# Sending the softmax denominators through DRAM instead of through TensorE

## The edit

The inverses of a group's sums ([128 queries, 2 steps x 2 heads]) are written to DRAM, value by value, so that queries lie side by side there, and read back twice, once for each head, repeated over 64 partitions. The widening, the side transposes and the eviction of the sides are gone. The product with the values now alternates between two PSUM banks, the sides between four buffers, and the normalisation has a lag of four groups instead of three. The raw loads are cut in four parts of columns, those of the values in parts of blocks, and they are issued between the stores and loads of the inverses. At the end of the attention some of TensorE's work changes place, and it waits for the last normalised group only before the first product that uses the bank.

```diff
+    OUT_RING = 2
+    SIDES_RING = 4
...
+    RAW_PARTS = [(i * QK // 4, (i + 1) * QK // 4) for i in range(4)]
+    RAW_LANDED, V_LANDED = 16 * len(RAW_PARTS), 16 * 7
     unit = lambda n: divmod(n, HEAD_PAIRS)
 
-    D_LAG, T_LAG, S_LAG, V_LAG, X_LAG = 2, 2, 4, 4, 6
+    D_LAG, T_LAG, V_LAG, X_LAG = 2, 2, 4, 8
...
-        inverse = attn("inverse", [P, 2, 2, P], F32)
-        sides = attn("sides", [P, 2, 2 * P], F32)
+        sides = attn("sides", [P, 4, 2 * P], F32)
         neg_max = attn("neg_max", [P, PROBS_RING, 2], F32)
         total = attn("total", [P, PROBS_RING, 2], F32)
         unused = attn("unused", [P, 2], F32)
-        denominator = attn("denominator", [P, 2, 2, 2], F32)
+        denominator = attn("denominator", [P, 4, 2, 2], F32)
+        kept_inverse = nc.dram_tensor("kept_inverse", (GROUPS, 2, 2, P), F32, kind="Internal").ap()
...
+        def out_bank(k):
+            return 6 + k // 2 % OUT_RING
+
         def out_at(k, h, lo, hi):
-            return psum[h * DH:(h + 1) * DH, 6, lo * HALF:hi * HALF]
-
-        def outs_at():
-            return psum[:, 6, 0:2 * P]
-
-        def sides_at(lo, hi):
-            return psum[:, 7, lo:hi]
+            return psum[h * DH:(h + 1) * DH, out_bank(k), lo * HALF:hi * HALF]
+
+        def outs_at(k):
+            return psum[:, out_bank(k), 0:2 * P]
...
-                sp.dma_start(raw[n % 2][:, :], qk[b, pair, :, :]).then_inc(raw_loaded[n % 2], 16)
+                for lo, hi in RAW_PARTS:
+                    sp.dma_start(raw[n % 2][:, lo:hi], qk[b, pair, :, lo:hi]).then_inc(raw_loaded[n % 2], 16)
 
             def load_values(n):
                 if n > 1:
                     sp.wait_ge(out_ready, NB // 2 * (n - 1))
                 b, pair = unit(n)
-                sp.dma_start(values[n % 2][:, :, :], v[b, pair, :, :].rearrange("p (n d) -> p n d", n=NB)
-                             ).then_inc(v_loaded[n % 2], 16)
-                for lo, hi in ((0, HALF), (HALF, TAIL)):
-                    sp.dma_start(half_values[n % 2][lo:hi, :, :],
-                                 v_halves[b, pair, lo:hi, :].rearrange("p (n d) -> p n d", n=2 * NB)
-                                 ).then_inc(v_loaded[n % 2], 16)
+                blocks = v[b, pair, :, :].rearrange("p (n d) -> p n d", n=NB)
+                halves = v_halves[b, pair, :, :].rearrange("p (n d) -> p n d", n=2 * NB)
+                for lo in range(0, NB, NB // 2):
+                    part = slice(lo, lo + NB // 2)
+                    sp.dma_start(values[n % 2][:, part, :], blocks[:, part, :]).then_inc(v_loaded[n % 2], 16)
+                sp.dma_start(half_values[n % 2][HALF:TAIL, :, :], halves[HALF:TAIL, :, :]).then_inc(v_loaded[n % 2], 16)
+                for lo in range(0, 2 * NB, NB // 2):
+                    part = slice(lo, lo + NB // 2)
+                    sp.dma_start(half_values[n % 2][0:HALF, part, :], halves[0:HALF, part, :]).then_inc(v_loaded[n % 2], 16)
+
+            def inverse_out(g):
+                sp.wait_ge(inverted, g + 1)
+                sp.dma_start(kept_inverse[g, :, :, :].rearrange("k h q -> q (k h)"),
+                             denominator[:, g % SIDES_RING, :, :].rearrange("p k h -> p (k h)"),
+                             allow_slow_non_contiguous=True
+                             ).then_inc(inverse_stored[g % 2], 16)
+
+            def inverse_in(g):
+                sp.wait_ge(inverse_stored[g % 2], 16 * (g // 2) + 16)
+                if g >= SIDES_RING:
+                    sp.wait_ge(x_copied, g - SIDES_RING + 1)
+                for h in range(2):
+                    rows = kept_inverse[g, :, h, :]
+                    sp.dma_start(sides[h * DH:(h + 1) * DH, g % SIDES_RING, :].rearrange("p (k q) -> p k q", k=2),
+                                 rows.unsqueeze(0).to_broadcast([DH, 2, P])).then_inc(sides_loaded[g % SIDES_RING], 16)
...
-            sp.wait_ge(keys_loaded[1], 16)
             load_values(0)
             load_raw(1)
             load_values(1)
-            for n in range(2, UNITS):
-                load_raw(n)
-                if n in (2, 3):
-                    load_up(0, n - 2)
-                elif n in (4, 5):
-                    load_down(0, n - 4)
-                load_values(n)
+            for g in range(GROUPS):
+                if g:
+                    inverse_in(g - 1)
+                inverse_out(g)
+                for n in range(2, UNITS):
+                    if g == NB // 2 * n - 4:
+                        load_raw(n)
+                        if n in (2, 3):
+                            load_up(0, n - 2)
+                        elif n in (4, 5):
+                            load_down(0, n - 4)
+                    if g == NB // 2 * n - 2:
+                        load_values(n)
+            inverse_in(GROUPS - 1)
...
-            def widen(it, k):
-                g = groups(it, k)
-                pool.wait_ge(inverted, g + 1)
-                if due(g - 1):
-                    pool.wait_ge(sides_ready, g - 1)
-                pool.sem_inc(widen_begun, 1)
-                pool.tensor_copy(inverse[:, group_slot(k), :, :].rearrange("p k (h d) -> p (k h) d", h=2),
-                                 denominator[:, group_slot(k), :, :].rearrange("p k h -> p (k h)").unsqueeze(2)
-                                 .to_broadcast([P, 4, DH])).then_inc(widened, 1)
...
-            def sides_to_sbuf(it, k):
-                g = groups(it, k)
-                act.wait_ge(sides_ready, g + 1)
-                if due(g - 1):
-                    act.wait_ge(x_copied, g - 1)
-                act.activation(sides[:, group_slot(k), :], sides_at(0, 2 * P), ACT.Copy).then_inc(sides_copied, 1)
...
+                    if n == 2:
+                        act.wait_ge(up_ready, 4 * n)
...
             def denominators(it, k):
                 g = groups(it, k)
                 dve.wait_ge(exps_ready, 4 * g + 4)
-                if due(g - 1):
-                    dve.wait_ge(widened, g - 1)
-                dve.tensor_scalar(denominator[:, group_slot(k), :, :], total[:, ring(k):ring(k) + 2, :], 1e-9, None, op0=ALU.add,
+                if due(g - SIDES_RING + 1):
+                    dve.wait_ge(inverse_stored[g % 2], 16 * (g // 2 - SIDES_RING // 2) + 16)
+                dve.tensor_scalar(denominator[:, g % SIDES_RING, :, :], total[:, ring(k):ring(k) + 2, :], 1e-9, None, op0=ALU.add,
                                   op1=ALU.add, accum_out=unused[:, 0:1]).then_inc(denominators_ready, 1)
 
             def invert(it, k):
-                dve.wait_ge(denominators_ready, groups(it, k) + 1)
-                dve.reciprocal(denominator[:, group_slot(k), :, :], denominator[:, group_slot(k), :, :]).then_inc(inverted, 1)
+                g = groups(it, k)
+                dve.wait_ge(denominators_ready, g + 1)
+                dve.reciprocal(denominator[:, g % SIDES_RING, :, :], denominator[:, g % SIDES_RING, :, :]).then_inc(inverted, 1)
...
             def normalise(it, k):
-                dve.wait_ge(out_ready, groups(it, k) + 1)
+                g = groups(it, k)
+                dve.wait_ge(out_ready, g + 1)
+                dve.wait_ge(sides_loaded[g % SIDES_RING], 32 * (g // SIDES_RING) + 32)
                 flat = x_all[:, :, :].rearrange("p j t -> p (j t)")
                 b, pair = unit(2 * (it + k // BODY) + PAIR(k))
                 at = pair * TOKENS + b * SEQ + BLOCK(k) * P
-                dve.tensor_tensor(flat[:, at:at + 2 * P], outs_at(), sides[:, group_slot(k), :], ALU.mult).then_inc(x_copied, 1)
+                dve.tensor_tensor(flat[:, at:at + 2 * P], outs_at(k), sides[:, g % SIDES_RING, :], ALU.mult).then_inc(x_copied, 1)
...
-            normalise(HEAD_PAIRS, -6)
             denominators(HEAD_PAIRS, -2)
             invert(HEAD_PAIRS, -2)
+            normalise(HEAD_PAIRS, -8)
             transposed_to_sbuf(HEAD_PAIRS, -1)
+            normalise(HEAD_PAIRS, -6)
             normalise(HEAD_PAIRS, -4)
             normalise(HEAD_PAIRS, -2)
...
-                    pe.wait_ge(raw_loaded[b], 16 * (it + b))
+                    pe.wait_ge(raw_loaded[b], RAW_LANDED * (it + b))
...
-            def side_transposes(it, k):
-                g = groups(it, k)
-                pe.wait_ge(widened, g + 1)
-                if due(g):
-                    pe.wait_ge(sides_copied, g)
-                for j in range(2):
-                    last = pe.transpose(sides_at(j * P, (j + 1) * P), inverse[:, group_slot(k), j, :], identity[:, :])
-                last.then_inc(sides_ready, 1)
-
             def values_product(it, k):
                 b, i, g = PAIR(k), BLOCK(k), groups(it, k)
                 pe.wait_ge(T_copied[0], g + 1)
                 pe.wait_ge(T_copied[1], g + 1)
-                pe.wait_ge(sides_copied, g + 1)
-                if due(g):
-                    pe.wait_ge(x_copied, g)
+                if due(g - OUT_RING + 1):
+                    pe.wait_ge(x_copied, g - OUT_RING + 1)
                 if i == 0:
```

(29 more changed lines are left out.)

## The program it belongs to

```python
scores = scale * np.matmul(q, k.transpose(0, 1, 3, 2))
keep = is_sink | in_window            # 4 sinks, window of 128
scores = np.where(keep, scores, -1000000000.0)
scores = scores - np.max(scores, axis=-1, keepdims=True)
a = np.exp(scores)
a = a / (np.sum(a, axis=-1, keepdims=True) + 1e-09)
attn_out = np.matmul(a, v)
x = attn_out.transpose(0, 2, 1, 3).reshape(B * S, H * D)   # 1536 x 512
h = x @ w_in; x = (h * np.clip(h + 3.0, 0.0, 6.0) / 6.0) @ w_out       # 512 -> 2048 -> 512
h = x @ w_in2; out = (h * (1.0 / (1.0 + np.exp(-1.702 * h)))) @ w_out2
```

## Baseline

| | |
|---|---|
| time, median of 3 runs | 603.73 us (601.25 to 605.15) |
| the profiled execution's own time | 603.27 us |
| its span | 601.2 us |
| TensorE busy | 588.9 us, 98% |
| VectorE busy | 406.5 us, 68% |
| ScalarE busy | 270.9 us, 45% |
| GpSimd busy | 162.9 us, 27% |
| DMA moved | 121.45 MB in 17019 packets |
| last normalisation of the attention begins at | 94.7 us |
| eviction of the sides, ScalarE, 24 times | 383 ns each |
| widening, GpSimd, 24 times | 398 ns each |

### Its profile

One profiled execution on the slowest core, in us unless ns is written; L12 is line 12 of the kernel. 1 busy time (PEld: TensorE's weight loads), 2 busy tenths in 40 slices (PEclk: granted clock), 3 DMA queues, 4 the chain that ended last, 5 costly groups with the idle time before them and its releaser, 6 DMA issues.

```text
span 601.2 us, 12619 instructions
## 1 busy us (share of the span) xinstructions
PE 588.9 (98%) x4825; PEld 530.2 (88%) x4825; DVE 406.5 (68%) x816; ACT 270.9 (45%) x599; POOL 162.9 (27%) x167
## 2 busy tenths in 40 slices
PE   8799999999999999999999999999999999999997
PEld 6678879998889989899998989899898989989896
DVE  6659995779895555755456976899755467644543
ACT  5668984464554232623224756455423234321322
POOL 1134534879900000000001797894000000000000
PEclk9979999999999999999999999999999999999999
DMA  8646592687875353544533568678638445465501
GB/s 237 208 149 201 159 324 82 198 308 263 329 295 217 132 229 130 200 168 155 212 136 143 193 217 309 245 299 309 231 124 277 161 168 201 137 218 202 219 25 70
DMA packets 17019, 121.45 MB, mean 202 GB/s; under 512 B 1968, under 2 KB 2736, under 8 KB 10832
## 3 DMA queue, kind: packets, MB, share of 16 engines
q1 hardware_dynamic: 16544, 120.51, 56.2%
q10 hardware_dynamic: 432, 0.39, 0.2%
HBM read 88.39 MB, written 32.51 MB: 201 GB/s over the span
## 4 chain that ended last, share of the span: by engine, by line
PE 88%; DVE 4%; issue 3%; ACT 2%; DMA 2%; POOL 1%; SPq 0%; DVEq 0%; ACTq 0%; POOLq 0%
PE psum L1037 12%; PE psum L1039 12%; PE psum L1038 12%; PE psum L1077 7%; PE psum L1078 7%; PE psum L1079 7%; PE psum L1073 6%; PE psum L1072 6%; PE psum L1074 6%; PE psum L1000 2%; PE psum L958 2%; DMA raw<-qk 2%; PE psum L975 2%; PE psum L976 1%; PE psum L985 1%
## 5 line engine op out<-in xcount | busy, mean ns | idle before, releaser
L1037 PE MATMUL psum<-x_split,up_split 128*128 128x256 f32 x672 | 190.6, 284 | 0.4 <-POOL up_split L535 0.4
L1039 PE MATMUL psum<-x_split,up_split 128*128 128x256 f32 x672 | 190.1, 283 | 0.0
L1038 PE MATMUL psum<-x_split,up_split 128*128 128x256 f32 x672 | 190.1, 283 | 0.0
L1037 PEld LDWEIGHTS psum<-x_split,up_split 128*128 128x128 f32 x672 | 128.8, 192 | 3.7 <-POOL up_split L535 1.7
L1038 PEld LDWEIGHTS psum<-x_split,up_split 128*128 128x128 f32 x672 | 128.8, 192 | 1.6
L1039 PEld LDWEIGHTS psum<-x_split,up_split 128*128 128x128 f32 x672 | 128.8, 192 | 0.0
L535 POOL TENSOR_TENSOR up_split<-up_raw,up_split 128x512 fp32r<-128x512 f32 (+1 forms) x32 | 38.2, 1211 | 185.5 <-ACT up_split L619 185.5
L880 DVE TENSOR_TENSOR hidden<-psum,hidden 128x512 f32<-128x512 f32 x48 | 33.0, 687 | 77.7 <-PE psum L1039 77.7
L678 ACT ACTIVATE gated<-hidden,one_half 128x512 f32<-128x512 f32 x48 | 32.4, 716 | 99.3 <-DVE hidden L891 99.3
L1072 PE MATMUL psum<-gated_split,down_split 128*128 128x512 f32 x192 | 75.0, 391 | 0.0
L1077 PE MATMUL psum<-down_split,gated_split 128*128 128x512 f32 x192 | 75.0, 391 | 0.0
(11 more groups left out here) (89 smaller groups left out, 1011.0 us busy)
## 6 DMA issues: line engine op xcount, KB each, us to landing
up_split<-kept_up SPq DMA_DIRECT2D x32, 1792.0 KB, 7.3
kept_up<-up_split SPq DMA_DIRECT2D x16, 1792.0 KB, 8.6
up_raw<-w SPq DMA_DIRECT2D x16, 512.0 KB, 4.6
down_raw<-w SPq DMA_DIRECT2D x16, 512.0 KB, 9.3
raw<-qk SPq DMA_DIRECT2D x7, 782.0 KB, 6.6
values<-v_keys SPq DMA_DIRECT2D x8, 384.0 KB
half_values<-v_halves SPq DMA_DIRECT2D x8, 384.0 KB
out<-y_stage SPq DMA_DIRECT2D x12, 256.0 KB, 8.7
```

The source lines that it names most:

```text
L1037: pe.matmul(product_at(q), w_high, x_high, start=d == 0, stop=False)
L1038: pe.matmul(product_at(q), w_high, x_low, start=False, stop=False)
L1039: last = pe.matmul(product_at(q), w_low, x_high, start=False, stop=d == 1)
```

## A guess before measuring

The prediction took TensorE to bound the kernel, with VectorE as full from 55 to 85 us. It summed 603.7 - 6 (gains) + 3 (late loads) = 601 us, between 593 and 615.

## Measured

Run time went up by 32.8%.

The kernel after took 801.08 us (median of 4 runs, 796.48 to 802.55), against 602.49 us for the kernel before beside it (599.75 to 605.15): a ratio of 1.328, 95% interval 1.320 to 1.337. The change makes the kernel 33% slower.

What follows compares the result with a forecast made beforehand.

Steps and rivals of the forecast that it cites:

- removing the side transposes: Attention, 24 turns: frees at most 8.9 us of TensorE, of which 1.6 us and 4.1 us were counted as gain.
- the new end: End of the attention: asking for the last normalisation later, behind the next product, may hide another 0.5 us.
- 3 us charged for the DMA: Attention: loads of keys and values will be late here and there because of the added transfers, 3 us.
- one round trip is hidden: Attention: normalisation comes about three turns, some 9 us, after the inversion, so the DRAM trip should cost no wait.
- half of the 45 ns: Each turn's 768 small packets: at 22 ns each they add 1.1 us of all engines.
- the strongest case for the slow side: Attention: small packets cost 45 ns, 2.2 us a turn; DMA becomes the bound, turns stretch about 0.5 us, 616 us.
- the stretch where VectorE is full: Attention, 55 to 85 us and the 10 us before: about 13 turns give a third of their saving, 1.6 us.
- the sum of gains: Attention: 1.6 us and 4.1 us from the side transposes and 0.5 us from the later last normalisation, about 6 us.

## Looking back

### Why the prediction was wrong

The prediction was 601 us, between 593 and 615: 6 us of gain from removing the side transposes and from the new end, 3 us charged for the DMA. The kernel took 801 us. The step that failed is the statement that the normalisation comes about three turns, some 9 us, after the inversion, so that one round trip is hidden, with 3 us charged for late loads. The store that begins the trip takes 9 to 12 us until its semaphore comes (until it lands), and the queue that issues it waits for it before it issues the two reads (1.2 us) and the next store. So every turn of the attention became a store and two issues, 11.7 us, instead of the 3.1 us in which TensorE had done it: 24 turns, 293 us of attention instead of 95, and 801 us instead of 602. With the store and the wait for it left out and all the rest in place the kernel takes 602.1 us; the store is the cause of the whole loss.

**Why the store is slow.** It writes 512 values of 4 B to 2 KB of DRAM, sixteen of them, from sixteen partitions, to every 64 B. The same 512 values laid 64 B apart land in 2.8 us, and the kernel takes 643 us instead of 801; at 16 B apart 3.9 us and 656 us. The store's own packets are cheap: in a stretch with no loads they and those of two reads took 21 ns of an engine each and were over within about 2 us of the issue, and then 8 us passed, with one instruction packet in them, before the semaphore came. I had priced the store by what its packets take of the DMA engines, half of the 45 ns of a queue whose 432 packets I took for small ones. They carried 0.39 MB, 0.9 KB each, so that row priced no small packet, and that 22 ns came near the 14 to 21 ns measured is luck. Even the strongest case for the slow side, 45 ns a packet and 616 us, was worked out from it. The time to landing is what the kernel waits for, and no row of the kernel before had a store of such a form; its DMA rows were loads, and stores with rows of 2 KB and of 14 KB. The Trainium skill, DMA: Bandwidth & Descriptors, section Anatomy of one DMA, says, of transfers that GpSimd issues, that the fixed cost of a DMA is mostly the receipt of its last write, and that this "can cause a surprisingly long delay especially when the write target is HBM". The trace fits it, here for a store issued by SyncE: 8 us between the last packet and the semaphore. What the 8 us are spent on was not seen; the runs show only that 512 writes are slow where they lie close together, and that neither 512 writes apart nor 128 rows of 16 B in the same 2 KB (3.3 us) are.

**Where the 199 us went.** From the run without a store (602.1 us), stores to shared lines that nobody waits for cost 80 us (682 us), because the reads of the sides beside them land in 12.4 us instead of 3.2, so that VectorE waits 81 us for sides instead of 15.5, and the loads of weights land in 13 to 17 us instead of about 6. The DMA engines were nearly full too, 88% of 16 engines for 8.3 MB from 20 to 100 us, where stores 64 B apart left them at 75% for 14.4 MB. That is the bound that the slow case named, but not by the price of the small packets: with the stores on ScalarE's queue, where they can be told apart, theirs took 14 ns each, while a packet of the loads and reads beside them took 120 ns for 1.1 KB, instead of 64 ns for 1.2 KB without a store. Waiting for the stores costs the other 119 us. In that run the loads of keys and queries on SyncE's queue still took 9.4 us to landing instead of 3.3, so the hold-up isn't the order of one queue; the kernel took 695 us, since SyncE's queue issued its loads and reads on and the trips of several groups overlapped, 7.1 us a turn. The Trainium skill, DMA: Bandwidth & Descriptors, section Queues, rings and completion order, says that a semaphore's increment lands only after every earlier write of that DMA engine, across its queues. The trace fits that (9.4 us against 3.3 us), without showing that it is the reason; why the packets of the loads took longer stays open. At 64 B apart the stores cost 10 us by being there and 30 us more by the wait, by one execution each; how the 30 us divide between the queue that stands still and the longer trip stays open, because the run made for it, with the store issued before the wait for the one before, closed a loop of its own and took 654 us.

**The gains.** The prediction gave the removal of the side transposes 5.7 us, most of it outside the stretch where VectorE is full, and 0.5 us for the new end. With no store and the sides read for four groups only, so with nearly all of the price left out, the kernel takes 590.4 to 591.5 us. The loads in parts with the new end but with the side transposes kept take 596.0 us. The difference, 4.5 to 5.5 us, is about what removing them is worth; the sum of gains was of the right size, and how it divides between the stretches was not measured. The new end itself gave 0.6 us, within the spread.

**The price of the reads.** I charged 3 us for all transfers. The broadcast reads alone, with no store at all, cost 10.6 us (602.1 us with all 48 against 591.5 us with the first 8). Each takes 0.6 us of the queue; with all of them VectorE waited 15.5 us for sides instead of 4.7 us, and TensorE 8.5 us for keys and queries instead of 1.9 us. That already is more than the transposes gave. Without any trouble from the store the change would have ended level with the kernel before.

**What I didn't count.** I left the loads in parts out of the sum. Alone they make the kernel before faster, 596.6 us, ratio 0.989: TensorE had stood still for 2.7 and 2.5 us with a packet of an instruction queue on the way among rows of 3 to 6 KB, and ran at a clock of 0.55 after the second. With the loads in the places where the change puts them, and the store and most reads left out, the parts give nothing (590.4 us whole, 591.5 us in parts).

### What to carry to other kernels

Price a DMA that others wait for by its time to landing, from a row of the same form, and not by bytes or by what its packets take of the engines; single values that many partitions write side by side into DRAM can land three to four times later than the same values spread apart (about 10 us against 2.8 us here), and the loads and reads beside them landed in 9 to 17 us instead of 3 to 6 us. Before work is moved from a full engine to a queue, add up that queue's turn in order (store, landing, issue of the reads), because a queue that waits in order is an engine like any other. And look at short stalls that the profile puts down to "issue": if an instruction packet is under way among long rows, shorter rows or another order of the loads may win more (7 us of 603 here) than the change itself.

### What the runs showed of the hardware

- 512 values of 4 B in one store, 1, 4 or 16 to each 64 B of DRAM: 2.8, 3.9 and about 10 us to landing.
- During a store of the last kind a read whose bytes had moved within 3 us landed after 8 us (on the same queue), and loads of keys and queries on another queue took 9.4 us instead of 3.3 us.
- Beside such stores a packet of the loads and reads held its DMA engine for 120 ns (1.1 KB on the mean) instead of 64 ns (1.2 KB), while the stores' own packets of 4 B took 14 ns.
- 512 values of 4 B and 256 rows of 512 B, with no loads beside them, took 21 ns of a DMA engine a packet on the mean.
- A broadcast read of two 512 B rows to 64 partitions held its queue for 0.6 us to issue, a load of keys and queries to 128 partitions 0.33 us whole and 0.43 us as a quarter of the columns.
- TensorE stood still for 2.7 and 2.5 us with no wait that the profile shows, while one instruction packet was under way; with other sizes or another order of the loads these two stalls were gone, and 7 us of 603 with them.
